# Sliding-window attention with sinks ahead of two FFNs: scores by halves of 64 queries, sinks inside the second transpose

## The edit

The queries of a block go in two halves of 64. A row of scores now has 196 columns for every block: the half's 128 plus 64 keys in two parts, and the four sinks beside the second part. Four products of 64 queries each write one head's row block, two with 128 columns and two with 68. The second transpose of a head takes the 64 keys and the sinks together, so the transpose for sinks alone is gone. The product with the values reads, beside the whole blocks, a new array with the 64 values of a half and the sinks. One copy takes a whole bank of transposes in every step, also for block 0. The copy of the widened inverse is ScalarE's alone. Masks are put together by VectorE from two bands that GpSimd makes. The ring of probabilities has 12 places in place of 6, and the values of a pair are loaded ahead of the next pair's keys and queries.

```diff
+def half_plan(n_blocks, sinks):
+
+    width = P + P // 2 + sinks
+    columns, key_at = list(range(sinks)), []
     for block in range(n_blocks):
...
+        key_at.append(len(columns))
+        columns += list(range(block * P, (block + 1) * P))
+        columns += list(range(sinks))
+    return width, key_at, columns
...
+    WIDTH, KEY_AT, KEY_COLUMNS = half_plan(NB, SINKS)
+    HALF = P // 2
+    TAIL = HALF + SINKS
     KC = len(KEY_COLUMNS)
     assert QK == KC + SEQ
-    WIDTH = [sum(s[1] for s in segs) for segs in SEG]
-    WMAX = max(WIDTH)
-    WHOLE = [[s for s in segs if s[1] == P] for segs in SEG]
-    CUT = [any(s[1] < P for s in segs) for segs in SEG]
-    PROBS_RING = 6
-
-    kept = [kept_scores(i, SEG[i], n_sink, window).tobytes() for i in range(NB)]
-    distinct = sorted(set(kept), key=kept.index)
-    MASK_OF = [distinct.index(x) for x in kept]
-    MASK_AT = [kept.index(m) for m in distinct]
+    PROBS_RING = 12
+    MASKS = min(NB, 3)
 
     BODY = BATCH * NB
     ALL_STEPS = HEAD_PAIRS * BODY
-    FIRST_KEYS = [(0 if i == 0 else KEY_START[2 * i - 1] + WIDTH[2 * i - 1], KEY_START[2 * i + 1] + WIDTH[2 * i + 1])
-                  for i in range(3)]
-
-    T_LAG, D_LAG, S_LAG, V_LAG, X_LAG = 2, 2, 4, 4, 6
+    FIRST_KEYS = [(0 if i == 0 else KEY_AT[2 * i], KEY_AT[2 * i + 2] if i < 2 else KC) for i in range(3)]
+
+    D_LAG, T_LAG, S_LAG, V_LAG, X_LAG = 2, 2, 4, 4, 6
...
-        sink_values = [attn(f"sink_values{b}", [P, 2, P], F32) for b in range(2)]
+        half_values = [attn(f"half_values{b}", [TAIL, 2 * NB, P], F32) for b in range(2)]
         zeros = attn("zeros", [P, BANK], F32R)
-        masks = attn("masks", [P, len(MASK_AT), WMAX], F32)
+        masks = attn("masks", [P, MASKS, WIDTH], F32)
+        bands = attn("bands", [P, 2, P], F32)
         identity = place("identity", [P, P], F32, at_identity)
-        probs = attn("probs", [P, PROBS_RING, WMAX, 2], F32)
-        probs_T = attn("probs_T", [P, 4, 2, 2 * P], F32)
-        sides = attn("sides", [P, 2, 3 * P], F32)
+        probs = attn("probs", [P, PROBS_RING, 2, WIDTH], F32)
+        probs_T = attn("probs_T", [P, 4 * 4 * P + 2 * P], F32)
+        inverse = attn("inverse", [P, 2, 2, P], F32)
+        sides = attn("sides", [P, 2, 2 * P], F32)
         neg_max = attn("neg_max", [P, PROBS_RING, 2], F32)
...
+        def own_keys(b, h, i):
+            return raw[b][h * DH:(h + 1) * DH, KEY_AT[i]:KEY_AT[i] + P]
+
+        def tail_keys(b, h, i):
+            end = KEY_AT[max(i - 1, 0)] + P + SINKS
+            return raw[b][h * DH:(h + 1) * DH, end - TAIL:end]
+
+        def queries(b, h, i, half):
+            at = KC + i * P + half * HALF
+            return raw[b][h * DH:(h + 1) * DH, at:at + HALF]
...
+        def scores_at(k, h):
+            return psum[:, 2 * h + k % 2, 0:WIDTH]
+
+        def half_scores_at(k, h, half, lo, hi):
+            return psum[half * HALF:(half + 1) * HALF, 2 * h + k % 2, lo:hi]
+
+        def probs_at(k, h):
+            return probs[:, ring(k), h, :]
+
+        def transposed_at(k):
+            return psum[:, 4 + k % 2, :]
+
+        def probs_T_at(k):
+            return probs_T[:, k % 4 * 4 * P:(k % 4 + 1) * 4 * P]
+
+        def whole_T(k, h, half):
+            at = (k % 4 * 4 + 2 * h) * P + half * HALF
+            return probs_T[:, at:at + HALF]
+
+        def whole_T_of_both(k, h):
+            at, apart = (k % 4 * 4 + 2 * h) * P + HALF, 4 * P - HALF
+            return probs_T[:, at:at + 2 * apart].rearrange("p (k c) -> p k c", k=2)[:, :, 0:HALF]
+
+        def tail_T(k, h, half):
+            at = (k % 4 * 4 + 2 * h + 1) * P + half * HALF
+            return probs_T[0:TAIL, at:at + HALF]
+
+        def out_at(k, h, lo, hi):
+            return psum[h * DH:(h + 1) * DH, 6, lo * HALF:hi * HALF]
+
+        def outs_at():
...
             def load_body(it):
                 for b in range(BATCH):
-                    if b == 0 or not isinstance(it, int) or it < HEAD_PAIRS - 1:
-                        load_pair(it + b, 1 - b)
                     if due(it):
                         sp.wait_ge(out_ready, it * (BODY // 2) - (BATCH - 1 - b) * (NB // 2))
                         sp.sem_inc(v_begun, 1)
-                    elif b == 0:
-                        sp.wait_ge(sinks_cleared, 2)
                     sp.dma_start(values[b][:, :, :],
                                  v[b, bass.ds(it, 1), :, :].rearrange("a p n -> (a p) n")
                                  .rearrange("p (n d) -> p n d", n=NB)).then_inc(v_loaded[b], 16)
-                    for j in range(2):
-                        sp.dma_start(sink_values[b][2 * SINKS * j:2 * SINKS * (j + 1), j, :],
-                                     v_sinks[b, bass.ds(it, 1), :, :].rearrange("a p n -> (a p) n")).then_inc(v_loaded[b], 16)
+                    sp.dma_start(half_values[b][:, :, :],
+                                 v_halves[b, bass.ds(it, 1), :, :].rearrange("a p n -> (a p) n")
+                                 .rearrange("p (n d) -> p n d", n=2 * NB)).then_inc(v_loaded[b], 16)
+                    if b == 0 or not isinstance(it, int) or it < HEAD_PAIRS - 1:
+                        load_pair(it + b, 1 - b)
 
             def load_up(layer, p):
                 sp.dma_start(up_raw[:, p % 2, :, :].rearrange("p a n -> p (a n)"), (w1, w2)[layer][p, :, 0:2 * D]
...
+            pool.memset(bands[:, :, :], 0.0).then_inc(setup, 1)
             pool.memset(identity[:, :], 0.0).then_inc(setup, 1)
             pool.wait_ge(setup, 2)
+            pool.affine_select(out=bands[:, 0, :], in_=bands[:, 0, :], compare_op=ALU.is_ge, fill=MASKED, base=0,
+                               pattern=[[-1, P]], channel_multiplier=1).then_inc(setup, 1)
+            pool.affine_select(out=bands[:, 1, :], in_=bands[:, 1, :], compare_op=ALU.is_ge, fill=MASKED, base=window - P - 1,
+                               pattern=[[1, P]], channel_multiplier=-1).then_inc(setup, 1)
+            ordered = 4
+            pool.wait_ge(setup, ordered)
+            if window < P:
+                pool.affine_select(out=bands[:, 0, :], in_=bands[:, 0, :], compare_op=ALU.is_ge, fill=MASKED, base=window - 1,
+                                   pattern=[[1, P]], channel_multiplier=-1).then_inc(setup, 1)
+                ordered += 1
+                pool.wait_ge(setup, ordered)
+
             pool.affine_select(out=identity[:, :], in_=identity[:, :], compare_op=ALU.not_equal, fill=1.0,
+                               base=0, pattern=[[-1, P]], channel_multiplier=1).then_inc(setup, 1)
+            ordered += 1
+            pool.wait_ge(setup, ordered)
+            pool.nop().then_inc(bands_ready, 1)
...
             def exps(it, k, h):
                 act.wait_ge(masked, 2 * steps(it, k) + h + 1)
-                tile = probs[:, ring(k), 0:WIDTH[BLOCK(k)], h]
-                act.activation(tile, tile, ACT.Exp, bias=neg_max[:, ring(k), h:h + 1], scale=-1.0,
+                act.activation(probs_at(k, h), probs_at(k, h), ACT.Exp, bias=neg_max[:, ring(k), h:h + 1], scale=-1.0,
                                accum_out=total[:, ring(k), h:h + 1]).then_inc(exps_ready, 1)
 
             def transposed_to_sbuf(it, k):
-                n = len(WHOLE[BLOCK(k)]) * P
                 act.wait_ge(transposed, steps(it, k) + 1)
                 if due(groups(it, k) - 1):
                     act.wait_ge(out_ready, groups(it, k) - 1)
-                act.activation(probs_T[:, k % 4, :, 0:n], transposed_at(k, n), ACT.Copy).then_inc(T_copied[0], 1)
+                act.activation(probs_T_at(k), transposed_at(k), ACT.Copy).then_inc(T_copied[0], 1)
 
             def sides_to_sbuf(it, k):
-                if group_slot(k) == 0:
-                    return
                 g = groups(it, k)
                 act.wait_ge(sides_ready, g + 1)
                 if due(g - 1):
                     act.wait_ge(x_copied, g - 1)
-                at = 0 if CUT[BLOCK(k)] else P
-                act.activation(sides[:, 1, at:3 * P], sides_at(at, 3 * P), ACT.Copy).then_inc(sides_copied[1], 1)
+                act.activation(sides[:, group_slot(k), :], sides_at(0, 2 * P), ACT.Copy).then_inc(sides_copied, 1)
 
             def round_first_x(*turns):
...
+            def exps_of_step(it, k):
+                for h in range(2):
+                    exps(it, k, h)
+
+            unrolled([once_a_group(S_LAG, sides_to_sbuf), once_a_group(0, exps_of_step), once_a_group(T_LAG, transposed_to_sbuf),
+                      once_a_group(0, lambda it, k: exps_of_step(it, k + 1))], first_splits)
+            sides_to_sbuf(HEAD_PAIRS, -4)
+            transposed_to_sbuf(HEAD_PAIRS, -2)
             round_first_x(8, 9)
-            transposed_to_sbuf(HEAD_PAIRS, -2)
+            sides_to_sbuf(HEAD_PAIRS, -2)
             round_first_x(10, 11)
-            sides_to_sbuf(HEAD_PAIRS, -2)
 
...
+            dve.memset(masks[:, :, :], 0.0).then_inc(masks_cleared, 1)
+
+            def masked_part(m, half, lo, hi):
```

(232 more changed lines are left out.)

23 lines of the change are left out of this document (removed).

## The program it belongs to

```python
def _attn_ref(q, k, v, n_sink, window):          # q, k, v: (2, 8, 768, 64); n_sink 4, window 128
    scores = (1 / np.sqrt(D)) * np.matmul(q, k.transpose(0, 1, 3, 2))
    is_sink = pos[None, :] < int(n_sink)
    rel = pos[:, None] - pos[None, :]
    keep = is_sink | ((rel >= 0) & (rel < int(window)))
    scores = np.where(keep, scores, -1000000000.0)
    scores = scores - np.max(scores, axis=-1, keepdims=True)
    a = np.exp(scores)
    a = a / (np.sum(a, axis=-1, keepdims=True) + 1e-09)
    return np.matmul(a, v)

x = attn_out.transpose(0, 2, 1, 3).reshape(1536, 512)
h = x @ moe_w_in;  x = (h * np.clip(h + 3.0, 0.0, 6.0) / 6.0) @ moe_w_out    # 512 -> 2048 -> 512
h = x @ moe2_w_in; out = (h / (1 + np.exp(-1.702 * h))) @ moe2_w_out
```

## Where the time went without the edit

| | |
|---|---|
| time, median of 3 runs | 605.57 us (604.99 to 605.83) |
| profiled execution, its time and its span | 605.78 us, 604.0 us |
| busy over the span: TensorE, VectorE, ScalarE, GpSimd | 596.1, 410.5, 273.4, 168.8 us |
| granted clock of TensorE | 0.999 |
| attention ends, FFN is alone | about 98 us after the start |
| chain that ended last: TensorE's share | 89% |
| VectorE, copy of sinks and inverses (line 788), 128x384 and 128x256 | 8 of 552 ns and 4 of 419 ns |
| ScalarE, the same copy (line 611), 128x384 and 128x256 | 8 of 492 ns and 4 of 386 ns |
| ScalarE, exponentials of 128x260 (line 593) and of 128x128 | 64 of 537 ns and 16 of 411 ns |

### One profiled run, no edit

One profiled execution on the slowest core, in us unless ns is written; L12 is line 12 of the kernel. 1 busy time (PEld: TensorE's weight loads), 2 busy tenths in 40 slices (PEclk: granted clock), 3 DMA queues, 4 the chain that ended last, 5 costly groups with the idle time before them and its releaser, 6 DMA issues.

```text
span 604.0 us, 11151 instructions
## 1 busy us (share of the span) xinstructions
PE 596.1 (99%) x4089; PEld 529.1 (88%) x4089; DVE 410.5 (68%) x813; ACT 273.4 (45%) x587; POOL 168.8 (28%) x180
## 2 busy tenths in 40 slices
PE   8999999999999999999999999999999999999997
PEld 6878779898898989999898989999898999989896
DVE  5778996779896464765556987899755457644543
ACT  6778774456454232532324745456423234322322
POOL 3245441879910000000000797894000000000000
PEclk9999999999999999999999999999999999999999
DMA  7633281587876354453634568778637445455501
GB/s 237 229 124 141 95 334 36 193 296 252 309 311 229 138 193 173 151 215 132 231 123 157 191 222 287 259 282 309 229 139 261 174 157 211 135 212 209 214 29 70
DMA packets 16568, 119.09 MB, mean 197 GB/s; under 512 B 1936, under 2 KB 2832, under 8 KB 10384
## 3 DMA queue, kind: packets, MB, share of 16 engines
q1 hardware_dynamic: 16096, 118.20, 54.2%
q10 hardware_dynamic: 432, 0.39, 0.2%
HBM read 86.08 MB, written 32.51 MB: 196 GB/s over the span
## 4 chain that ended last, share of the span: by engine, by line
PE 89%; DVE 5%; issue 3%; ACT 2%; POOL 1%; DVEq 0%; ACTq 0%
PE psum L1030 12%; PE psum L1032 12%; PE psum L1031 12%; PE psum L1073 7%; PE psum L1072 7%; PE psum L1074 7%; PE psum L1067 6%; PE psum L1068 6%; PE psum L1069 6%; PE psum L960 4%; PE psum L1000 3%; PE psum L971 3%; DVE gated L902 1%; PE psum L1005 1%; POOL up_split L542 1%
## 5 line engine op out<-in xcount | busy, mean ns | idle before, releaser
L1030 PE MATMUL psum<-x_split,up_split 128*128 128x256 f32 x672 | 190.9, 284 | 0.5 <-POOL up_split L542 0.4
L1032 PE MATMUL psum<-x_split,up_split 128*128 128x256 f32 x672 | 190.1, 283 | 0.0
L1031 PE MATMUL psum<-x_split,up_split 128*128 128x256 f32 x672 | 190.1, 283 | 0.0
L1030 PEld LDWEIGHTS psum<-x_split,up_split 128*128 128x128 f32 x672 | 128.8, 192 | 4.9 <-POOL up_split L542 2.8
L1031 PEld LDWEIGHTS psum<-x_split,up_split 128*128 128x128 f32 x672 | 128.8, 192 | 1.6
L1032 PEld LDWEIGHTS psum<-x_split,up_split 128*128 128x128 f32 x672 | 128.8, 192 | 0.0
L542 POOL TENSOR_TENSOR up_split<-up_raw,up_split 128x512 fp32r<-128x512 f32 (+1 forms) x32 | 38.6, 1225 | 190.3 <-ACT up_split L633 190.3
L884 DVE TENSOR_TENSOR hidden<-psum,hidden 128x512 f32<-128x512 f32 x48 | 33.0, 687 | 77.5 <-PE psum L1032 77.5
L695 ACT ACTIVATE gated<-hidden,one_half 128x512 f32<-128x512 f32 x48 | 32.5, 719 | 100.2 <-DVE hidden L895 100.2
L1067 PE MATMUL psum<-gated_split,down_split 128*128 128x512 f32 x192 | 75.0, 391 | 0.0
L1068 PE MATMUL psum<-gated_split,down_split 128*128 128x512 f32 x192 | 75.0, 391 | 0.0
(11 more groups left out here) (80 smaller groups left out, 902.9 us busy)
## 6 DMA issues: line engine op xcount, KB each, us to landing
up_split<-kept_up SPq DMA_DIRECT2D x32, 1792.0 KB, 7.4
kept_up<-up_split SPq DMA_DIRECT2D x16, 1792.0 KB, 6.6
up_raw<-w SPq DMA_DIRECT2D x16, 512.0 KB, 8.6
down_raw<-w SPq DMA_DIRECT2D x16, 512.0 KB, 9.4
raw<-qk SPq DMA_DIRECT2D x7, 900.0 KB, 4.6
values<-v_keys SPq DMA_DIRECT2D x8, 384.0 KB
out<-y_stage SPq DMA_DIRECT2D x12, 256.0 KB, 8.6
raw<-qk SPq DMA_DIRECT2D x2, 194.0 KB, 4.1
```

The lines of the kernel that those rows point to most:

```text
L1030: pe.matmul(product_at(q), w_high, x_high, start=d == 0, stop=False)
L1031: pe.matmul(product_at(q), w_high, x_low, start=False, stop=False)
L1032: last = pe.matmul(product_at(q), w_low, x_high, start=False, stop=d == 1)
```

## Measured

Slower: a run takes 1.3% more time than it did.

The changed kernel takes 613.43 us (median, 612.56 to 614.10), the kernel before 605.70 us in the same series: a ratio of 1.0126, 95% interval 1.0106 to 1.0146. It is 1.3% slower, where 600.5 us was forecast. The profiled execution has a span of 610.5 us against 604.0, 6.5 us more.

The account below looks back on a forecast made before the run. TensorE was taken to bound most of the attention stage, VectorE its late part. Savings of 0.27 us a group, 6.5 us in 24 groups, less about 1.5 us given back, made 5 us: 600.5 us, range 594 to 613.

Parts of the forecast that it names:

- The path and the missing term: Attention stage, 24 groups in about 92 us: chain mostly along TensorE, a usual group 3.69 us; VectorE busier late.
- Scores: Scores of an attention group: 32 instructions, 0.65 to 1.08 us, 0.95 taken, saving 0.05 on the mean of 1.01.
- The way to a slower kernel that the prediction called the strongest: Scores: only two small products at once, 2.16 or 1.74 us, kernel about 616 us; chance of slower overall 0.33.
- Values and transposes: Attention group: values 1.46 to 0.98 us, 0.2 saved on average; sink transpose saves 0.1, block 0's extra transposes cost 0.08.
- The sum for a group: Attention group: savings in scores, values and transposes together 0.27 us, 6.5 us in 24 groups.
- VectorE: VectorE in attention gets lighter: a 196-column mask about 0.36 us, 0.07 less than with 260, four times a group.

## Afterwards

### Why the prediction was wrong

The change was forecast to make the kernel 5 us faster, 600.5 us with a range of 594 to 613; it made it 7.7 us slower, 613.4 us. The main cause is the load of the new array of half values. It has 68 partitions, and the trace shows stretches at about 100 GB/s with 0.24 to 0.28 of the 16 DMA engines busy, so the transfer used a quarter of them. With this load split in one of 64 and one of 4 partitions, the same bytes in the same order, the kernel took 601.5 us (ratio 0.9918 to the kernel before). With 80 partitions in one load, and more bytes, it took 602.6 us. The kernel before with the 68-partition load added, read by nothing, took 614.0 us against 605.7. The Trainium skill, "DMA: Bandwidth & Descriptors", section "Why a DMA increments its semaphore by 16 and not by 1", has the rule by which 68 gives 4 engines (4 divides it, no larger number up to 16 does); these runs agree with it. They do not show a count between 68 and 80, or what the load would cost the old kernel if it were spread.

Point by point. A group is two steps, and the seam is the point from which the FFN is alone (VectorE's first split of a down weight, at 97.75 us before and 104.24 us after).

- **The path and the missing term. This is the step that failed.** The prediction let the chain run along TensorE for most of the attention stage, so that the sum of its instructions gave the time. It priced instructions and left out what feeds them: it had no term for the added load, whose 408 KB stand behind 384 KB of values for each batch and pair of heads. At the start the first product with the values waited 6.0 us for it, and the second batch's keys and queries, behind it, cost another 1.3 us of waiting: by the fourth group's scores 7.65 us were lost. Near the end the third block of the FFN's up weights was issued 3.9 us later than before (79.24 against 75.34 us) and took 14.0 us from issue to landing in place of 7.5 to 8.4. GpSimd stood 5.5 us in front of its sums, the widened inverse stands behind these sums in its order, and TensorE waited 3.9 us for it: from the last scores to the seam 3.91 us were lost.
- **The clock.** The waits cost more than their length. TensorE worked 0.67 us of the five from 10 to 15 us and 1.98 of those from 15 to 20. The granted clock was 1.00 from 10 to 15 us, 0.57 from 15 to 20 and 0.50, the 1.2 GHz level, from 20 to 25, when TensorE worked all the time. Eight transposes then took 1.71 us (21.98 to 23.69), against 0.87 at full clock. No step of the prediction allowed for that, as the kernel before never left 1.00 in this stage.
- **Scores.** Estimated at 0.95 us a group if four quarters of the array work at once, 1.74 to 2.16 if two do. They took 0.70 us (28.87 to about 29.57 in the timeline, 32 instructions): four instructions on the four quarters start within 20 ns, and no fixed 27 ns a piece is left. On the mean of 1.01 us before this saves 0.31 us a group, where 0.05 was forecast. The Trainium skill, "TensorE: Matmul & The Clock Gate", Part 3, "Packing small matmuls", has such tiles starting about 4 ns apart; here it was three gaps in 20 ns, some 7 ns each. The way to a slower kernel that the prediction called the strongest was two at once, at about 616 us. The kernel did become slower, but not by this road.
- **Values and transposes.** Values of a usual group were put at 0.98 us in place of 1.46 and took 1.07; with block 0, which was to gain nothing, they took 0.95 where it was 0.81 before. On average that saves 0.21 us, and 0.2 was forecast. A transpose was taken at 0.12 us and took 0.11.
- **The sum for a group.** 0.27 us were forecast. A group at full clock went from 3.69 us (3.21 with block 0) to 3.14 (3.03), 0.43 on average, so the gain was larger than forecast, by the scores. Over the 20 groups from the fourth group's scores to the last group's it came to 5.07 us, 0.25 each, as low clock and short pauses took a part. That this is so near to 0.27 is luck. All of it and more was lost outside these groups, to the load.
- **VectorE.** The mask of 196 columns was put at 0.36 us and took 0.350; from 70 to 80 us it was busy 10.00 of 10 us as before, and TensorE 9.91 in place of 9.27, so VectorE did not hold the pace back by more than before.
- **Values loaded first.** The change issues the values of a pair ahead of the next pair's keys and queries, and the prediction gave this nothing. With only the order put back, 610.7 us; with the split and the order put back, 601.0 against 601.5 with the split alone. So the order hardly matters, and not measurably once the load is spread.

Where do the 12 us of the split go? In its trace the fourth group's scores start at 11.67 us (8.1 us earlier than in the changed kernel), and from the last scores to the seam it takes 9.6 us (83.34 to 92.97) in place of 16.1. In between it is 3.3 us slower than the changed kernel. The clock does not explain this, as its mean is 0.95 in both; TensorE's idle time does, 5.6 us of the stretch in place of 2.6 (changed kernel first, split second):

```profile
19.78:88.13 68.35, 65.78 (x1377) 58.20 (x1377) 56.94 (x271) 54.38 (x204) 26.64 (x42) 0.95 0.60 181
...
11.67:83.34 71.67, 66.05 (x1379) 58.33 (x1376) 57.44 (x273) 55.40 (x209) 26.56 (x42) 0.95 0.63 201
```

Most of it are two holes of 2.0 and 2.5 us. The first ends at 16.76 us and the second is this one:

```profile
27.46 0.22 PE L964 MATMUL psum<-raw 64*64 64x68 f32 x1
30.21 0.38 PE L965 MATMUL psum<-raw 64*64 64x68 f32 x2 [2.53 <-issue]
30.52 0.69 PE L987 MATMUL psum<-identity,inverse 128*128 128x128 f32 x2
```

It breaks off in the middle of a run of products that wait for no semaphore, and from 27.4 to 30.3 us the queue that brings instructions moved one packet:

```profile
q8 instruction: 1, 0.02, 2.1%
```

TensorE goes through about twice as many instructions a microsecond as before (552 against 272 from 40 to 65 us). That it ran out of instructions fits both rows, but this was not tried, and it stays open. These holes are no part of the slowdown's main cause. By estimate from their length the repaired kernel would gain some 4.5 us more without them than the 4.6 it does.

### What to carry to other kernels

Before a change adds or reshapes a load, write its partition count down and price it by the share of DMA engines that it can use; the cheap repairs that were measured here are a split of 68 in 64 and 4 and a padding to 80, a multiple of 16, even with more bytes. One narrow load also delays the wide ones behind it, so look for its cost in waits that name other buffers or another engine, and add to them what the clock gives up after the pause. A sum over the busy engine's instructions holds only if each new input is also shown to be there in time.

### What the runs showed of the hardware that was not expected

- A load of 68 partitions and 408 KB moved at about 100 GB/s with a DMA share of 0.24 to 0.28; the same bytes as 64 and 4 partitions, or 480 KB as 80 partitions, ran with the other loads at up to 400 GB/s. The difference for the kernel was 12 and 11 us of 613.
- Four f32 products of 64 rows by 64 columns of the array work at once: 32 instructions in 0.70 us, 22 ns each, where before the instructions of products on 64 rows by 128 columns took 135 ns each with 260 columns and, by estimate from a group with block 0 (four with 128 and four with 256 columns in 0.86 us), about 80 with 128. The trace shows the first instruction of each of the four products within 20 ns and then the second of each (from 29.03 us), so the two instructions of one product need not follow each other:

```profile
28.87 0.32 PE L959 MATMUL psum<-raw 64*64 64x128 f32 x1
28.88 0.32 PE L960 MATMUL psum<-raw 64*64 64x128 f32 x1
28.88 0.32 PE L959 MATMUL psum<-raw 64*64 64x128 f32 x1
28.89 0.32 PE L960 MATMUL psum<-raw 64*64 64x128 f32 x1
29.03 0.27 PE L959 MATMUL psum<-raw 64*64 64x128 f32 x1
```

- After pauses of 6.0 and 1.3 us with little work between them TensorE was at the 1.2 GHz level from 20 to 25 us, at a granted clock of 0.50; behind one pause of 2.5 us in the split kernel (to 30.21 us) the granted clock from 30 to 40 us was 0.68 on the mean.
